# Re-ordering the passage from a gated MLP to a mixture of experts on one core

### Which function is being tuned?

```python
xn = x / rms(x) * rms_g                       # 3072 x 320
x2 = (silu(xn @ w_gate) * (xn @ w_val)) @ w_out   # hidden 1536
logits = x2 @ moe_gate                        # 3072 x 8
P = np.exp(logits - logits.max())
for _ in range(8):
    P /= P.sum(1, keepdims=True) + 1e-09      # per token
    P /= P.sum(0, keepdims=True) + 1e-09      # per expert
    P *= N / E
for e in range(E):
    out += P[:, e:e+1] * (np.maximum(x2 @ w1[e], 0.0) @ w2[e])   # hidden 1024
```

### What does the change do?

The first expert's weights are split in the second half of the MLP's last block, one piece behind each low part. The sums are no longer cleared: the first expert writes them, its first block unscaled at first and multiplied by the gate once the rounds are done. The logits are formed with the router's weights as stationary side (32 columns) and 512 tokens moving, copied to SBUF and turned back by transposes; VectorE adds the high and the low part in one reduction. Between the MLP's blocks the next block's first up product goes ahead of the last down product, and at the MLP's end the first expert's first up product does. The relu of the first four units goes ahead of Exp, and each round does the low part of the unit four later than before.

```diff
-    e_up = [ws(f"e_up{i}", [P, 5, F2], F32R) for i in range(2)]
-    e_dn = [ws(f"e_dn{i}", [P, 2, FC2, DM], F32R) for i in range(2)]
+        e_dn[i] = ws(f"e_dn{i}", [P, FC2, 2, DM], F32R)
+    lg = nc.alloc_sbuf_tensor_at("lg", [P, 2, BT], F32, offset=w_off + 4 * (5 * F2 + 2 * FC2 * DM))
...
-    wr = sm("wr", [P, 3, 2, E], F32R)
+    wr = sm("wr", [P, 3, 4, E], F32R)
...
             # GpSimd
             def mlp_lo(blk, k0, tail, prep):
+                last_blk = isinstance(blk, int) and blk == NB - 1
...
+                        if last_blk and i >= FC1 // 2:
+                            pool.wait_ge(bank_full, 2 * W_FIRST)
+                            if i == FC1 // 2:
+                                split_expert_piece(0, 0, 0)
+                            split_expert_piece(0, 0, i - FC1 // 2 + 1)
...
-            pool.wait_ge(down_done, FC1 * NB)
-            split_expert(0, 0)
-            pool.wait_ge(bank_full, 2 * (END + 2))
-            pool.memset(acc[:, :, :], 0.0).then_inc(acc_zeroed, 1)
+            split_expert_piece(0, 0, 7)
+            pool.wait_ge(bank_full, 2 * W_SECOND)
+            for i in range(8, NPIECE2):
+                split_expert_piece(0, 0, i)
...
             # ScalarE
+            act.wait_ge(down_done, FC1 * NB - 1)
+            relu(0, 0)
+            act.wait_ge(down_done, FC1 * NB)
...
+            for blk in range(LG_FIRST):
+                copy_logits(blk)
+            for j in range(TPB):
+                tile = TPB * (NB - 1) + j
+                act.wait_ge(x2_turned, j + 1)
+                act.activation(x_hi[:, :, tile * P:(tile + 1) * P],
+                               acc_bank[j][:, 0:3 * P].rearrange("p (t n) -> p t n", n=P), ACT.Copy).then_inc(x2_hi, 1)
+            for blk in range(LG_FIRST, NB):
+                copy_logits(blk)
+            for fc in range(1, 4):
+                relu(fc, fc)
             act.wait_ge(sk_step, 3)
             act.activation(sk_p[:, :, :], sk_p[:, :, :], ACT.Exp).then_inc(exp_done, 1)
...
             # VectorE
             def mlp(blk, q0, tail, prep_next):
...
+                        if i == 0 and tail:
+                            copy_x2(blk - 1)
...
-                copy_x2(blk)
...
+            dve.wait_ge(sk_step, 2)
+            dve.tensor_reduce(sk_max[:, :], sk_p[:, :, :], AX.XY, ALU.max).then_inc(max_ready, 1)
+            lo(1, 1)
+            lo(2, 2)
+            dve.wait_ge(max_ready, 2)
+            dve.tensor_scalar(sk_p[:, :, :], sk_p[:, :, :], sk_gmax[:, 0:1], None, ALU.subtract).then_inc(sk_step, 1)
+            lo(3, 3)
+            dve.wait_ge(exp_done, 1)
+
+            def keep_out(blk):
+                dve.wait_ge(unit_used, 2 + FC2 * (blk + 1))
+                for j in range(TPB):
+                    dve.tensor_copy(acc[:, TPB * blk + j, :], acc_bank[j][:, 0:DM]).then_inc(acc_added, 1)
+
+            def gate_kept(blk):
+                dve.wait_ge(acc_added, TPB * (blk + 2))
+                for j in range(TPB):
+                    tile = TPB * blk + j
+                    dve.tensor_scalar(acc[:, tile, :], acc[:, tile, :], gates[:, 0, tile:tile + 1], None, ALU.mult)\
+                       .then_inc(sk_step, 1)
...
             def sk_round(i):
...
-                lo(i, i)
+                lo(4 + i, (4 + i) % FC2)
+                if 4 + i == FC2:
+                    keep_out(0)
...
             # TensorE
             def mlp(blk, q0, tail, prep_next):
...
-                mlp_down(blk, FC1 - 1)
+                if prep_next:
+                    mlp_up(q0 + len(steps), len(steps) % 2, blk + 1, 0)
+                    mlp_down(blk, FC1 - 1)
...
+            def logits(blk):
+                wait_pos(pe, lg_copied, blk - 2)
+                at, bank = slice(BT * blk, BT * (blk + 1)), h_bank[1 + blk % 3]
+                for t in range(2):
+                    mm(bank[0:32, :], wr[:, t, :, :].rearrange("p s e -> p (s e)"), x_hi[:, t, at], start=(t == 0),
+                       stop=False)
+                for t in range(3):
+                    mm(bank[0:E, :], wr[:, t, 0, :], x_lo[:, t, at], start=False, stop=False)
+                mm(bank[0:32, :], wr[:, 2, :, :].rearrange("p s e -> p (s e)"), x_hi[:, 2, at], start=False)\
+                    .then_inc(logits_done, 1)
...
             blocks(pe, mlp)
...
+            piece_ready(6)
+            pe.wait_ge(pair_free, END - 1)
+            expert_up(0, 0, 0, 0)
+            mlp_down(NB - 1, FC1 - 1)
+            pe.wait_ge(wr_split, 5)
+            for blk in range(LG_FIRST):
+                logits(blk)
+            for j in range(TPB):
+                pe.wait_ge(x2_copied, TPB * (NB - 1) + j + 1)
...
+            turn_logits(0, h_bank[1], LG_FIRST)
+            for blk in range(LG_FIRST, NB):
+                if blk == NB - 1:
+                    pe.wait_ge(x2_lo, TPB)
+                logits(blk)
+            pe.wait_ge(sk_step, 1)
+            expert_up(0, 1, 0, 1)
+            turn_logits(1, h_bank[2], NB - LG_FIRST)
+
+            for fc in range(1, FC2 + 1):
+                if fc > 1:
+                    if fc == 2:
+                        pe.wait_ge(sk_step, 2)
+                    expert_up(0, fc % FC2, fc // FC2, fc)
+                if fc % 2:
+                    piece_ready(7 + fc // 2)
+                expert_down(0, fc - 1, 0, fc - 1)
```

More of the change, by code:

```diff
@@ L109, in build_program @@
     ws = Carve(w_off, acc_off)
-    e_up = [ws(f"e_up{i}", [P, 5, F2], F32R) for i in range(2)]
-    e_dn = [ws(f"e_dn{i}", [P, 2, FC2, DM], F32R) for i in range(2)]
+    e_up, e_dn = [None, None], [None, None]
+    for i in range(2):
+        e_up[i] = ws(f"e_up{i}", [P, 5, F2], F32R)
+        e_dn[i] = ws(f"e_dn{i}", [P, FC2, 2, DM], F32R)
+    lg = nc.alloc_sbuf_tensor_at("lg", [P, 2, BT], F32, offset=w_off + 4 * (5 * F2 + 2 * FC2 * DM))
     acc = Carve(acc_off, small_off)("acc", [P, NT, DM], F32)
@@ L329, in build_program @@
         x2_copied = sem("x2_copied")
+        x2_turned = sem("x2_turned")
+        x2_hi = sem("x2_hi")
+        x2_lo = sem("x2_lo")
         logits_done = sem("logits_done")
+        lg_copied = sem("lg_copied")
+        lg_turned = sem("lg_turned")
         sk_step = sem("sk_step")
@@ L336, in build_program @@
         col_summed = sem("col_summed")
-        acc_zeroed = sem("acc_zeroed")
         unit_full = sem("unit_full")
@@ L370, in build_program @@
         END = BODY * NB - 2
+        W_FIRST, W_SECOND = END - FC1 // 2, END
+        LG_FIRST = P // 32
         def valid(n):
@@ L686, in _ @@
                     pool.memset(wr[:, 2, 1, :].bitcast(F32), 0.0).then_inc(wr_split, 1)
-                    pool.wait_ge(wr_split, 2)
+                    pool.memset(wr[:, :, 2:4, :].bitcast(F32), 0.0).then_inc(wr_split, 1)
+                    pool.wait_ge(wr_split, 3)
                     pool.tensor_tensor(wr[:, 0:2, 1, :], wr_in[:, 0:2, :], wr[:, 0:2, 0, :].bitcast(F32), ALU.subtract)\
                         .then_inc(wr_split, 1)
-                    pool.wait_ge(wr_split, 3)
+                    pool.wait_ge(wr_split, 4)
                     pool.tensor_tensor(wr[REST:P, 2, 0, :], wr_in[REST:P, 2, :], wr[REST:P, 2, 0, :].bitcast(F32),
                                        ALU.subtract).then_inc(wr_split, 1)
-                    pool.wait_ge(wr_split, 4)
+                    pool.wait_ge(wr_split, 5)
                 if 0 <= i < EARLY:
@@ L711, in rms, with split_expert_piece @@
                 pool.tensor_tensor(rinv[:, :], msq[:, :], minus_half[:, :], ALU.pow).then_inc(rinv_ready, 1)
+            def split_expert_piece(par, e, i):
+                if i < 6:
+                    cols = slice(i % 2 * F2 // 2, (i % 2 + 1) * F2 // 2)
+                    src = stage[:, i % 2, 0:F2 // 2]
+                    parts = up_parts(e_up[par], i // 2, cols)
+                else:
+                    c = 2 * (i - 6)
+                    src = stage[:, i % 2, 0:2 * DM].rearrange("p (c n) -> p c n", n=DM)
+                    parts = e_dn[par][:, c:c + 2, 0, :], e_dn[par][:, c:c + 2, 1, :]
+                split_piece(i % 2, NPIECE1 // 2 + NPIECE2 // 2 * e + i // 2 + 1,
+                            2 * (NPIECE1 + NPIECE2 * e + i), src, *parts)
             def mlp_lo(blk, k0, tail, prep):
+                last_blk = isinstance(blk, int) and blk == NB - 1
                 for kind, i in schedule(tail, prep):
@@ L734, in split_expert @@
                 for i in range(NPIECE2):
[L735 to L744, removed]
-            pool.wait_ge(down_done, FC1 * NB)
-            split_expert(0, 0)
-            pool.wait_ge(bank_full, 2 * (END + 2))
-            pool.memset(acc[:, :, :], 0.0).then_inc(acc_zeroed, 1)
+                    split_expert_piece(par, e, i)
+            split_expert_piece(0, 0, 7)
+            pool.wait_ge(bank_full, 2 * W_SECOND)
+            for i in range(8, NPIECE2):
+                split_expert_piece(0, 0, i)
             pool.wait_ge(max_ready, 1)
@@ L915, in _, with relu, copy_logits @@
             blocks(act, mlp)
```

(128 more changed lines are left out.)

### Where does the old version spend its time?

How to read it: one execution, slowest core, us unless ns; L and a number is a source line. 1 busy time by engine, 2 the same in 40 slices (tenths; PEclk the granted TensorE clock), 3 DMA queues, 4 the chain that set the end, 5 groups by cost and what they waited for, 6 DMA issues and landing times.

```text
span 2438.1 us, 53109 instructions
## 1 busy us (share of the span) xinstructions
PE 2254.7 (92%) x22288; PEld 2047.0 (84%) x22288; DVE 739.3 (30%) x1165; ACT 444.3 (18%) x723; POOL 474.0 (19%) x684
## 2 busy tenths in 40 slices
PE   1688888867999999999999999999999999999999
PEld 1688787856888888889999999999999999999998
DVE  6455644211222222152222222222222222222222
ACT  0121212211222222111111111111111111111111
POOL 2434442205322222432030020110200300300000
PEclk9988988977999999889999999999999999999999
DMA  3455544312000000101010010010100100100000
GB/s 78 95 107 94 110 90 92 61 37 60 19 13 13 17 4 0 40 23 34 0 48 0 2 45 0 17 30 0 38 10 0 47 0 0 39 0 0 11 22 32
DMA packets 216458, 81.01 MB, mean 33 GB/s; under 512 B 181120, under 2 KB 200576, under 8 KB 216320
## 3 DMA queue, kind: packets, MB, share of 16 engines
q1 hardware_dynamic: 160016, 71.10, 12.2%
q10 hardware_dynamic: 56304, 7.87, 2.0%
HBM read 66.34 MB, written 12.58 MB: 32 GB/s over the span
## 4 chain that ended last, share of the span: by engine, by line
PE 74%; issue 13%; POOL 5%; DVE 3%; DMA 2%; SPq 2%; ACT 1%; ACTq 0%; POOLq 0%; DVEq 0%
PE pair L1625 32%; PE pair L1637 29%; PE pair L1335 12%; POOL h_lo L720 3%; DVE ruv L998 1%; DMA stage<-in_moe_w_dram 1%; SPq L422 1%; DVE q_ex L958 0%; PE pair L1606 0%; POOL tt L674 0%; DMA a_raw<-in_a_T_dram 0%; ACT uv_s L785 0%; POOL tt_tmp L669 0%; DVE x_bk L993 0%; PE pair L1427 0%
## 5 line engine op out<-in xcount | busy, mean ns | idle before, releaser
L1637 PE MATMUL pair<-e_dn,h_hi 128*128 128x320 f32 x3072 | 681.2, 309 | 6.0 <-DVE h_lo L1252 6.0
L1625 PE MATMUL pair<-x_hi,e_up 128*128 (+1 forms) x1920 | 627.0, 392 | 0.0
L1637 PEld LDWEIGHTS pair<-e_dn,h_hi 128*128 128x128 f32 x3072 | 530.2, 188 | 36.2 <-issue 6.9
L1252 DVE SCALAR_TENSOR_TENSOR h_lo<-pair,h_hi 128x512 fp32r<-128x512 f32 x384 | 265.5, 692 | 961.6 <-ACT h_hi L927 961.3
L1637 PE MATMUL pair<-e_dn,h_lo 128*128 128x320 f32 x1536 | 475.1, 309 | 0.0
L1625 PE MATMUL pair<-x_lo,e_up 128*128 (+1 forms) x1152 | 454.5, 395 | 0.0
L927 ACT ACTIVATE h_hi<-pair 128x512 fp32r<-128x512 f32 x384 | 229.9, 599 | 1147.8 <-PE pair L1625 1147.8
L1625 PEld LDWEIGHTS pair<-x_hi,e_up 128*128 128x128 f32 x1920 | 361.6, 188 | 66.3
L1637 PEld LDWEIGHTS pair<-e_dn,h_lo 128*128 128x128 f32 x1536 | 288.8, 188 | 0.0
L1625 PEld LDWEIGHTS pair<-x_lo,e_up 128*128 128x128 f32 x1152 | 217.0, 188 | 33.7
L639 POOL CAST e_up<-stage 128x512 fp32r<-128x512 f32 x48 | 29.4, 613 | 860.6 <-PE pair L1637 831.9
(11 more groups left out here) (153 smaller groups left out, 2132.9 us busy)
## 6 DMA issues: line engine op xcount, KB each, us to landing
stage<-in_moe_w_dram SPq DMA_DIRECT2D x96, 128.0 KB, 2.6
stage<-in_moe_w_dram SPq DMA_DIRECT2D x64, 160.0 KB, 2.9
w_ext<-in_w_T_dram SPq DMA_DIRECT2D x48, 80.0 KB
w_chk<-in_w_dram SPq DMA_DIRECT2D x16, 240.0 KB, 3.1
x_raw<-in_b_T_dram SPq DMA_DIRECT2D x24, 160.0 KB
x_raw<-in_k_T_dram SPq DMA_DIRECT2D x24, 160.0 KB
a_raw<-in_a_T_dram SPq DMA_DIRECT2D x24, 160.0 KB
uv_s<-in_v_dram ACTq DMA_DIRECT2D x48, 80.0 KB, 3.3
```

The costliest lines, as they stand in the source:

```text
L1252: dve.scalar_tensor_tensor(out=h_lo[:, fc % 2, :], in0=h_bank[fc % 4][:, :], scalar=0.0, in1=h_hi[:, fc % 2, :].bitcast(F32), op0=ALU.max, ...
L1625: last = pe.matmul(bank[:, :], weights[:, wt, cols], x[:, xt, at], start=(i == 0), stop=(i == len(parts) - 1))
L1637: last = pe.matmul(acc_bank[j][:, 0:DM], h[:, fc % 2, cols], weights[:, part, fc, :], start=(fc == 0 and i == 0), stop=(fc == chunks - 1 a ...
```

### How fast was the old version?

| | |
|---|---|
| time, median of 3 runs | 2429.74 us (2424.62 to 2445.13) |
| the profiled execution: its own time, its span | 2439.78 us, 2438.1 us |
| TensorE matmul busy | 2254.7 us (92%) |
| VectorE, ScalarE, GpSimd busy | 739.3 (30%), 444.3 (18%), 474.0 us (19%) |
| mean granted TensorE clock | 0.957 |

### What was predicted before the run?

The prediction took TensorE to set the end, busy in the MLP and experts with a chain of hand-offs between; 6 + 33.7 - 2.5 = 37 us gave 2393 us, 8 times in 10 between 2383 and 2405.

### What happened to the run time?

Faster: a run takes 1.6% less time than it did.

The changed kernel takes 2401.14 us (median of 4 runs, 2400.93 to 2407.32) beside 2433.55 us (median of 4 runs, one more than in the table before; 2424.62 to 2445.13) for the kernel before: ratio 0.9844, 95% interval 0.9811 to 0.9876. The profiled execution took 2400.93 us, its span is 2399.2 us.

What follows compares the result with a forecast made beforehand.

Steps and rivals of the forecast that it cites:

- Covering the wait at the block ends gives about 6 us.: Between MLP blocks: next up product ahead of the last down covers five TensorE waits of about 1.2 us, about 6 us.
- The third up product ends 33.7 us sooner.: Passage from MLP to experts: third expert up product ends near 1026.1 instead of 1059.77, 33.7 us sooner.
- 8.3 us for the logits and 3 for turns and a wait: In the passage: thirty-six logits matmuls of 512 columns make 8.3 us; transposes and one short wait about 3 (estimate).
- VectorE's keeping and gating cost 2 to 3 us of new waits.: Between the rounds: VectorE must keep and gate four tiles, costing 2 to 3 us of new waits.
- Splitting in the last block fits.: MLP's last block: GpSimd idles 4.11 us a unit; a piece needs a 0.61 us cast and a 1.29 us-like subtraction.
- The way to slower that was named: Pieces wait for loads, delaying low parts (32 us), and logits at half clock (8 us): 2433 us; slower overall 0.05.
- The 22 us of new waits in the rounds: Added to the way to slower: new waits in the rounds take its 2433 us to 2455 us.
- the logits run at half clock: In the passage: the 32-row logits still run at half clock, 8 us; this alone gives 2401 us.
- The 37 us: Whole gain forecast for the kernel: 6 + 33.7 - 2.5 = 37 us, so 2393 us.

### Why was the prediction right, and where its sum was off?

The forecast was 2393 us in a range of 2383 to 2405, and faster; measured were 2401.14 us, 32.4 us less than the kernel before.

**Main cause.** Between the MLP and the experts two chains ran side by side, and the change shortened both. One was TensorE's: 144 logits matmuls with 8 or 16 moving columns, 28.8 us, nearly all of it at a granted clock of 0.50. The other was GpSimd's: ten weight pieces from the last down product on, 6.5 us of clearing, 5.9 us more until the partition maximum at 1050.73 us, and behind that Exp, relu and the first low part. In the kernel before GpSimd's chain ended last: VectorE had its maximum at 1043.8 us, while GpSimd cleared until 1044.8 us and had the 5.9 us still ahead of it:

```profile
1038.34 6.50 POOL L750 MEMSET acc<- 128x7680 f32 x1
...
1043.42 0.35 DVE L1245 TENSOR_REDUCE sk_max<-sk_p 128x1 f32<-128x192 f32 x1
```

The stretch from the copy of the last block's result to the sixth expert unit (one up and one down product each) fell from 62.0 to 27.1 us, which is 34.9 of the 38.9 us between the two traces. Neither chain shortened alone gives that. The new logits put alone into the kernel before gave 0.8 us of that stretch and no difference in time (ratio 1.0015, 0.9984 to 1.0046), since TensorE then waited 13.6 us for weights and 9.3 us for the low part. With everything changed but the logits (the tokens standing again) the stretch took 53.0 us, 9.0 less than before; the new logits on top of that gave the other 25.9. With everything changed but the early splitting, TensorE stood for 16.2 us and the kernel took 2417.4 us.

**"Covering the wait at the block ends gives about 6 us."** Right. TensorE's waits for the MLP's low part fell from 10.6 to 3.4 us in the traces; with the down product put first again at the five block ends they rose by 6.6 us, the MLP's stage by 7.8, and the kernel took 2408.98 us.

**"The third up product ends 33.7 us sooner."** Right in mechanism and close in size. 8.3 us for the logits and 3 for turns and a wait were forecast; from the last down product's end (1004.4 us) to the next up product 10.3 us went by, at a clock of 1.00. The MLP's end and the passage together gave 41.7 us, where 6 and 33.7 make 39.7. As reasons why the third up product came late before, the prediction named the 5.90 us ahead of the partition maximum and the relu behind Exp. It left out that splitting and clearing held GpSimd until 1044.8 us, and the relu's order was worth only 1.6 us in the changed kernel.

**"VectorE's keeping and gating cost 2 to 3 us of new waits."** Wrong: there were none, and no row stood behind the term. The four copies took 1.7 us and the four gatings 1.3, and TensorE waited for nobody from 985 to 1100 us.

**"Splitting in the last block fits."** Right: GpSimd kept 2.20 us of idle in a unit with a piece. The way to slower that was named, pieces that push the low parts back, did not appear. (The 22 us of new waits in the rounds that the prediction added to this way come from no row either.)

**The 8 us between 2393 and 2401.** They are not in the stages that the prediction priced; those gave 41.7 us instead of 37 in the two traces. Nor did the logits run at half clock, for which the prediction had named just 2401 us: their granted clock was 1.00, and that this number came out is chance. The step that missed was to take the whole gain off one median and to hold the recurrence ahead of the MLP for fixed. The 37 us were taken off 2429.74 us, a median of three, but the profiled execution whose rows were read took 2439.78 us, 10.0 us more; between the two profiled executions 38.9 us went, 41.7 less the 2.9 us by which the MLP's first Square came later. So 10.0 us more to start from, less the 1.9 us by which 38.9 exceeds 37, leave the 8 us. The first Square came anywhere from 542.3 to 550.2 us in eight traces, while the stage from the sixth expert unit to the end repeated to 0.2 us. The kernel before lay between 2421.18 and 2453.88 us in 25 later executions with a median of 2435.78 us, and the fastest and the slowest had a mean granted clock of 0.964 and 0.954. That the scatter of those executions comes from the same early stage was not shown, and one trace does not fit it well: the profiled execution of the kernel before lay above every one of these medians, with its first Square at 545.4 us, in the middle of the eight.

**What two smaller parts were worth in the end.** With relu and the low parts back behind Exp the stretch grew by 1.6 us. With the clearing back it grew by 6.1 us: 3.0 us of wait for a low part that stood behind the late maximum, and about as much again at half clock. Each is one execution, read by its stages.

### What carries over to other kernels?

Where two chains meet at a hand-over, read when each would end without the other before pricing a change to one: shortening the 28.8 us of logits was worth 0.8 us as long as GpSimd's chain ended later, and 25.9 us once that chain was out of the way. Let the side with the many columns move, so that few long matmuls take the place of many short ones (36 at full clock for 144 at half). And price a stop of TensorE together with the clock behind it: 3.0 us of wait cost 6.1, 16.2 cost 19.1, 1.3 cost 1.6, in one trace each.

### What did the runs show of the hardware?

- A TensorE that is busy without a pause can still be granted half its clock. With tokens standing and 8 or 16 columns moving, the profile shows it busy for 5.00 of 5 us and a granted clock of 0.50 (1.2 of 2.4 GHz) for over 25 us; with 32 or 8 columns of the router standing and 512 columns moving it stayed at 1.00 through all 36 matmuls. Waits ahead of the logits are not the difference: with the new logits alone in the kernel before, TensorE waited 2.3 and 1.7 us ahead of them as in the kernel before, and the clock stayed at 1.00. What it is about the short matmuls stays open. The Trainium skill, page "TensorE: Matmul & The Clock Gate", section "What's actually happening", says that the gate goes by how busy the engine has been recently. The trace agrees for the stops of 3.0 and 16.2 us, behind which the clock was 0.50; for the short matmuls the profile's busy share does not show it.
- The first partition reduction after GpSimd's other work came 5.82 to 6.12 us after that work in five traces, with nothing shown in between, and this time was hidden where GpSimd reached the reduction early (27.3 us of idle time, then the maximum at once). The Trainium skill, page "GPSIMD Engine Reference", section "2.1 Instruction dispatch", gives about 6 us for loading the code at the first call of a freshly loaded kernel, without an instruction in the profile. The traces agree in the length and in that nothing is shown; that code is loaded here they do not show.
- Ahead of an expert's down product a stop of 1.3 us (relu put back behind Exp) left the granted clock at 1.00; one of 3.0 us (the clearing put back) did not. Ahead of the short logits matmuls, with the tokens standing again in the changed kernel, a stop of 1.3 us was followed by 0.50 (0.76 from 1005 to 1007 us, then 0.50).
